# Batch 0's two attention units side by side, attention matmuls cut to the nonzero 64-wide halves

### What does this kernel compute?

```python
# x [8,8,512,64], state [8,8,32,64]: batches, heads, tokens / states, width
def attn(x, state):
    scores = 1/8 * x @ state.T                 # 512 x 32 per head
    a = exp(scores - max_row); a /= sum_row + 1e-9
    xread = a @ state                          # token read
    scores2 = 1/8 * state @ x.T                # 32 x 512 per head
    a2 = exp(scores2 - max_row); a2 /= sum_row + 1e-9
    sread = a2 @ x                             # state read
    return concatenate([xread, sread], axis=2) # 544 rows per head

def moe(x, w_in, w_out):                       # 4352 x 512, ffn 2048
    r = maximum(x @ w_in, 0)
    return (r * r) @ w_out

def moe2(x, expert_emb, tau, w1, w2):          # 8 experts, 512 -> 1024 -> 512
    # each row goes to the expert with the greatest cosine logit, scaled by its gate
    out[mask] = gate_w * (maximum(x[mask] @ w1[e], 0) @ w2[e])

out = moe2(moe(rows_of(attn(x, state)), w_in, w_out), ...)
```

### Which lines change?

Batch 0's two units alternate job by job (0, 8, 1, 9, ...); unit 1 has its own buffers, its own pair of PSUM banks and its own semaphores, all gathered in a `Lane`. Its loads no longer wait for unit 0. The first two weight transfers are issued among GpSimd's constants and not behind them, the filler matmuls are fewer (20 after jobs instead of 44), and the weight splits stand behind other jobs. The first block waits for each column group of its input and not for all. In all batches the scores (job 3) are two matmuls of 64 columns each in place of two accumulated ones of 128, the state read (job 6) streams 64 columns in place of 128, and a token read (16 to 19) contracts over the 64 partitions of its two heads, alternately the lower and the upper half, in place of all 128.

```diff
-WARM_AFTER = {0: 2, 2: 3, 3: 3, 4: 10, 5: 4, 8: 2, 10: 3, 11: 3, 12: 10, 13: 4}
-
-SPLITS_AT = {5: (0,), 10: (1,), 13: (2,), 19: (3,)}
+WARM_AFTER = {8: 2, 10: 2, 3: 2, 11: 2, 12: 10, 13: 2}
+
+SPLITS_AT = {10: (0,), 3: (1,), 15: (2,), 19: (3,)}
...
+        pair = ExitStack()
+        ctx = pair
+        x_head1 = sb("x_head1", [P, 2, S])
+        score1 = sb("score1", [P, TT, P])
+        s_blk_t1 = sb("s_blk_t1", [P, 2, P])
+        s_raw1 = sb("s_raw1", [P, D])
+        mx_1 = sb("mx_1", [P, TT * UH])
+        sm_1 = sb("sm_1", [P, TT * UH])
+        mx2_1 = sb("mx2_1", [P, 1])
+        nb2_1 = sb("nb2_1", [P, 1])
+        sm2_1 = sb("sm2_1", [P, 3])
+        pair.close()
+        ctx = first
...
+        Lane = namedtuple("Lane", "bank job_done evac unit_seq x_head score attn s_blk_t mx sm mx2 nb2 sm2")
+        lane0 = Lane(JOB, job_done, evac, unit_seq, x_head, score, attn, s_blk_t, mx, sm, mx2, nb2, sm2)
+        lane1 = Lane(YB, job_done1, evac1, unit_seq1, x_head1, score1, attn1, s_blk_t1, mx_1, sm_1, mx2_1, nb2_1,
+                     sm2_1)
+
+        def beside(a, k):
+            return isinstance(a, int) and a == 0 and UJOBS <= k < 2 * UJOBS
+
+        def lane(a, k):
+            return lane1 if beside(a, k) else lane0
+
+        def passed(a, k):
+            return 0 if isinstance(a, int) and a == 0 and k < 2 * UJOBS else UJOBS
+
         def jobs(a, k):
-            return a * BJOBS + k + 1
+            return k % UJOBS + 1 if beside(a, k) else a * BJOBS + k + 1 - passed(a, k)
 
         def x_tok_of(a, g):
             return x_tok1 if isinstance(a, int) and a == 0 and g == 1 else x_tok
 
         def evacs(a, k):
-            return a * (BJOBS // 2) + k // 2 + 1
+            return k % UJOBS // 2 + 1 if beside(a, k) else a * (BJOBS // 2) + k // 2 + 1 - passed(a, k) // 2
+
+        def chained(a, k):
+            return 0 if isinstance(a, int) and a == 0 else (a * UNITS + k // UJOBS - 1) * UNIT_SEQ
+
+        def first_steps():
+            for s in range(UJOBS):
+                for g in range(UNITS):
+                    yield g * UJOBS + s
...
-                if not (isinstance(u, int) and u == 0):
+                beside_first = isinstance(u, int) and u == 1
+                if not (isinstance(u, int) and u <= 1):
                     sp.wait_ge(sbd_ready, u)
-                sp.dma_start(s_raw[:, :], s_v[bass.ds(a, 1), g * P:(g + 1) * P, :].rearrange("a p d -> p (a d)")
-                             ).then_inc(ld_s, 16)
+                sp.dma_start((s_raw1 if beside_first else s_raw)[:, :],
+                             s_v[bass.ds(a, 1), g * P:(g + 1) * P, :].rearrange("a p d -> p (a d)")
+                             ).then_inc(ld_s1 if beside_first else ld_s, 16)
                 x_dst = x_tok_of(a, g)
...
+            def load_weights(k):
+
+                f = k // 2 * 2
+                dst = stage[:, (k % 2) * 1024:(k % 2 + 1) * 1024]
+                if k >= 2:
+                    pool.wait_ge(wlo_done, k - 1)
+                if k % 2 == 0:
+                    pool.dma_start(dst.rearrange("p (c f) -> p c f", c=CD),
+                                   win_v[:, :, f * P:(f + 2) * P]).then_inc(ld_w[0], 16)
+                else:
+                    pool.dma_start(dst.rearrange("p (f d) -> p f d", f=2), wout_v[:, f:f + 2, :]).then_inc(ld_w[1], 16)
...
+            for k in range(2):
+                load_weights(k)
             c.link(nc.gpsimd.memset(half[:, :], 0.5))
...
-                bank = PS[:, JOB + k % 2, :]
-                if not (isinstance(a, int) and a == 0 and k < 2):
-                    pe.wait_ge(evac[k % 2], evacs(a, k - 2))
+                L = lane(a, k)
+                bank = PS[:, L.bank + k % 2, :]
+                if not (isinstance(a, int) and a == 0 and k < 2 * UJOBS and k % UJOBS < 2):
+                    pe.wait_ge(L.evac[k % 2], evacs(a, k - 2))
                 if k >= UNITS * UJOBS:
                     p = k - UNITS * UJOBS
-                    last = nc.tensor.matmul(bank, s_blk[:, p // 2, (p % 2) * P:(p % 2 + 1) * P], wide[:, p // 2, :],
-                                            start=True, stop=True)
-                    last.then_inc(job_done, 1)
+                    if isinstance(a, int) and a == 0 and p % 2 == 0:
+                        last_of = p // 2 * UJOBS + UJOBS - 1
+                        pe.wait_ge(lane(a, last_of).evac[1], evacs(a, last_of))
+                    r = p % 2 * PAIR
+                    last = nc.tensor.matmul(bank, s_blk[r:r + PAIR, p // 2, p % 2 * P:(p % 2 + 1) * P],
+                                            wide[r:r + PAIR, p // 2, :], start=True, stop=True)
+                    last.then_inc(L.job_done, 1)
                     return
                 g, s = k // UJOBS, k % UJOBS
...
                 elif s == 3:
-                    pe.wait_ge(evac[0], evacs(a, k - 1))
+                    pe.wait_ge(L.evac[0], evacs(a, k - 1))
                     for t in range(TT):
                         for j in range(2):
-                            last = nc.tensor.matmul(bank[:, t * P:(t + 1) * P], x_head[:, j, t * P:(t + 1) * P],
-                                                    s_blk_t[:, j, :], start=(j == 0), stop=(j == 1))
+                            at = t * P + j * PAIR
+                            last = nc.tensor.matmul(bank[:, at:at + PAIR], L.x_head[:, j, t * P:(t + 1) * P],
+                                                    L.s_blk_t[:, j, j * PAIR:(j + 1) * PAIR], start=True, stop=True)
                 elif s == 4:
-                    pe.wait_ge(evac[1], evacs(a, k - 1))
...
                 elif s == 6:
-                    pe.wait_ge(evac[1], evacs(a, k - 1))
+                    pe.wait_ge(L.evac[1], evacs(a, k - 1))
                     for j in range(2):
                         for t in range(TT):
-                            last = nc.tensor.matmul(bank[:, j * P:(j + 1) * P], x_tok_of(a, g)[:, t, j * P:(j + 1) * P],
-                                                    score[:, t, :], start=(t == 0), stop=(t == TT - 1))
+                            last = nc.tensor.matmul(bank[:, j * PAIR:(j + 1) * PAIR],
+                                                    x_tok_of(a, g)[:, t, j * P:(j + 1) * P],
+                                                    L.score[:, t, j * PAIR:(j + 1) * PAIR],
+                                                    start=(t == 0), stop=(t == TT - 1))
...
                 for c in range(CD):
+                    if isinstance(i, int) and i == 0:
+                        pe.wait_ge(evac[c % 2], evacs(0, UNITS * UJOBS + c))
...
-                if a is not None or n == S:
+                if isinstance(b, int) and b == 0:
+                    pass
+                elif a is not None or n == S:
                     pe.wait_ge(evac[0], evacs(b, BJOBS - 2))
...
-            for k in range(BJOBS):
+            for k in first_steps():
                 job(0, k)
                 keep_warm(WARM_AFTER.get(k, 0))
+            for k in range(UNITS * UJOBS, BJOBS):
+                job(0, k)
...
+                    greatest(a, k)
+                    by_token(a, k)
+                    by_state(a, k)
...
+            def greatest(a, k):
+
+                L = lane(a, k)
+                seq = Chain(dve, L.unit_seq, chained(a, k) + 1)
+                dve.wait_ge(L.job_done, jobs(a, k))
+                seq.link(nc.vector.tensor_reduce(L.mx2[:, :], PS[:, L.bank + k % 2, :], AX, ALU.max))
+                nc.vector.tensor_scalar(L.nb2[:, :], L.mx2[:, :], -SCALE, None, ALU.mult).then_inc(nb2_ready, 1)
+
+            def by_token(a, k):
+
+                L = lane(a, k)
+                g = k // UJOBS
+                seq = Chain(dve, L.unit_seq, chained(a, k) + 2)
+                dve.wait_ge(L.evac[0], evacs(a, k))
+                seq.link(nc.vector.tensor_scalar(L.sm2[:, 1:2], L.sm2[:, 0:1], 1e-9, None, ALU.add))
+                seq.link(nc.vector.reciprocal(L.sm2[:, 2:3], L.sm2[:, 1:2]))
+                nc.vector.tensor_scalar(wide[:, g, :], wide[:, g, :], L.sm2[:, 2:3], None,
+                                        ALU.mult).then_inc(a2_ready, 1)
+
+            def by_state(a, k):
+
+                L = lane(a, k)
+                seq = Chain(dve, L.unit_seq, chained(a, k) + 4)
+                dve.wait_ge(exp_done, a * UNITS + k // UJOBS + 1)
+                at = L.attn.rearrange("p t (h n) -> p (t h) n", n=NS)
+                seq.link(nc.vector.tensor_reduce(L.sm[:, :], at, AX, ALU.add))
+                seq.link(nc.vector.tensor_scalar(L.sm[:, :], L.sm[:, :], 1e-9, None, ALU.add))
+                seq.link(nc.vector.reciprocal(L.sm[:, :], L.sm[:, :]))
+                nc.vector.tensor_tensor(at, at,
+                                        L.sm[:, :].rearrange("p (c n) -> p c n", n=1).broadcast_to([P, TT * UH, NS]),
+                                        ALU.mult).then_inc(a_ready, 1)
+                assert 4 + seq.n == UNIT_SEQ
...
+            for g in range(UNITS):
```

(100 more changed lines are left out.)

13 lines of the change are left out of this document (removed).

### What did one profiled run look like?

One profiled execution on the slowest core, in us unless ns is written; L12 is line 12 of the kernel. 1 busy time (PEld: TensorE's weight loads), 2 busy tenths in 40 slices (PEclk: granted clock), 3 DMA queues, 4 the chain that ended last, 5 costly groups with the idle time before them and its releaser, 6 DMA issues.

```text
span 1431.7 us, 23724 instructions
## 1 busy us (share of the span) xinstructions
PE 1397.9 (98%) x6869; PEld 1156.3 (81%) x6870; DVE 623.2 (44%) x1313; ACT 549.2 (38%) x908; POOL 207.7 (15%) x322
## 2 busy tenths in 40 slices
PE   8999999999999999999999999689999999999997
PEld 7788887887887887888887889678888878888886
DVE  4544445444545444444543446863222263313521
ACT  3554534534434434435344344233212253222521
POOL 2110000000000000000000000333223354324432
PEclk9999999999999999999999999799999999999999
DMA  4330000000101001001000000453111154212211
GB/s 154 101 104 16 31 16 16 29 16 26 32 2 45 15 1 45 16 0 45 15 0 30 1 30 1 162 192 104 37 44 44 38 205 162 95 44 97 95 39 39
DMA packets 66835, 78.11 MB, mean 55 GB/s; under 512 B 44624, under 2 KB 44656, under 8 KB 66672
## 3 DMA queue, kind: packets, MB, share of 16 engines
q1 hardware_dynamic: 51744, 40.39, 9.1%
q0 software_dynamic: 9984, 28.34, 5.8%
q10 hardware_dynamic: 5072, 8.93, 1.7%
HBM read 59.81 MB, written 18.89 MB: 55 GB/s over the span
## 4 chain that ended last, share of the span: by engine, by line
PE 93%; DVE 3%; ACT 1%; issue 1%; DMA 0%; POOL 0%; ACTq 0%; DVEq 0%; POOLq 0%
PE PS L540 26%; PE PS L524 26%; PE PS L633 15%; PE PS L659 14%; PE PS L644 2%; PE PS L491 2%; PE PS L506 2%; PE PS L467 2%; PE PS L615 1%; PE PS L485 1%; DVE sel_b L1167 1%; PE PS L458 1%; PE PS L500 1%; PE PS L511 0%; PE PS L496 0%
## 5 line engine op out<-in xcount | busy, mean ns | idle before, releaser
L977 DVE TENSOR_TENSOR g_lo<-relu_g,g_hi 128x512 fp32r<-128x512 f32 (+1 forms) x144 | 95.5, 663 | 401.5 <-ACT g_hi L761 401.3
L748 ACT ACTIVATE relu_g<-PS 128x512 f32<-128x512 f32 (+1 forms) x144 | 82.9, 576 | 413.9 <-PE PS L524 400.2
L540 PE MATMUL PS<-wout_hi,g_hi 128*128 128x512 f32 x544 | 227.8, 419 | 2.0 <-DVE g_lo L977 1.9
L524 PE MATMUL PS<-xt_hi,win_hi 128*128 128x512 f32 (+1 forms) x576 | 218.0, 379 | 1.5 <-DVE xt_lo L924 1.5
L524 PE MATMUL PS<-xt_hi,win_lo 128*128 128x512 f32 (+1 forms) x576 | 217.7, 378 | 0.0
L524 PE MATMUL PS<-xt_lo,win_hi 128*128 128x512 f32 (+1 forms) x576 | 217.3, 377 | 0.0
L540 PE MATMUL PS<-wout_hi,g_lo 128*128 128x512 f32 x544 | 212.9, 391 | 0.0
L540 PE MATMUL PS<-wout_lo,g_hi 128*128 128x512 f32 x544 | 212.2, 390 | 0.0
L985 DVE CUSTOM_DVE_ANT_0 junk<-y_sb,emb 128x512 bf16<-128x512 f32 x256 | 176.3, 689 | 6.3 <-DVE logit_blk L985 2.0
L633 PE MATMUL PS<-we_hi,xg_hi 128*128 (+1 forms) x312 | 126.8, 407 | 1.9 <-DVE xg_lo L1216 1.4
L524 PEld LDWEIGHTS PS<-xt_hi,win_hi 128*128 128x128 f32 x576 | 108.3, 188 | 22.6 <-DVE xt_lo L924 2.3
(11 more groups left out here) (218 smaller groups left out, 1909.2 us busy)
## 6 DMA issues: line engine op xcount, KB each, us to landing
we_raw<-in_moe_w_dram SPq DMA_DIRECT2D x28, 1024.0 KB, 5.5
moe_rows<-y_sb ACTq DMA_DIRECT2D x32, 256.0 KB, 2.2
x_tok<-in_x_dram SPq DMA_DIRECT2D x60, 128.0 KB, 2.6
y_sb<-in_moe_w_in_dram POOLq DMA_DIRECT2D x8, 512.0 KB, 3.9
y_sb<-in_moe_w_out_dram POOLq DMA_DIRECT2D x8, 512.0 KB, 3.9
emb<-in_moe_expert_emb_dram SPq DMA_DIRECT2D x1, 2048.0 KB, 11.8
x_g<-moe_rows,gather_idx POOLq DMA_INDIRECT x42, 3.4
gate_g<-gates,gather_idx POOLq DMA_INDIRECT x40, 2.3
```

The source lines that it names most:

```text
L524: last = nc.tensor.matmul(PS[:, f % 2, 0:n], w[:, c, f * P:(f + 1) * P], v[:, c, 0:n], start=(m == 0), stop=(m == 3 * CD - 1))
L540: last = nc.tensor.matmul(PS[:, YB + t, :], v[:, f % 2, t * P:(t + 1) * P], w[:, f, :], start=(f == 0 and m == 0), stop=(f == CF1 - 1 and ...
L748: nc.scalar.activation(relu_t[:, 0:n], PS[:, f % 2, 0:n], ACT.Relu).then_inc(relu_done, 1)
L977: nc.vector.tensor_tensor(g_lo[:, f % 2, 0:n], g_full[:, 0:n], g_hi[:, f % 2, 0:n].bitcast(F32), ALU.subtract).then_inc(glo_done, 1)
```

### How long did it take before?

| | before |
|---|---|
| median of three runs | 1433.01 us (1432.84 to 1433.39) |
| the profiled execution: time, span | 1433.4 us, 1431.7 us |
| TensorE busy, matmuls | 1397.9 us, 98% |
| VectorE, ScalarE, GpSimd busy | 623.2, 549.2, 207.7 us |
| TensorE's share of the chain that ended last | 93% |
| mean granted clock | 0.991 |

### What did the forecast say?

TensorE was taken to bound every full block, a chain of small steps batch 0's attention. 1433.0 less 8.3 (start), 0 (halves) and 5.3 (token reads) gave 1419.4 us; predicted 1419.5, range 1411 to 1427.

### What happened to the run time?

Run time stayed within half a per cent, down by 0.38%.

| | before | after |
|---|---|---|
| median | 1432.99 us (1432.83 to 1433.39, 6 runs) | 1428.88 us (1422.22 to 1431.04, 6 runs) |
| ratio | | 0.9962, 95% interval 0.995 to 0.9974 |
| profiled execution: time, span | 1433.4, 1431.7 us | 1431.04, 1429.3 us |
| mean granted clock | 0.991 (profiled execution) | 0.981 (profiled execution), 0.981 to 0.990 over the runs |

Faster by 0.38%, 4.1 us, outside the range of 1411 to 1427. The runs after scatter over 9 us, those of before over 0.6. The mean clock goes with the time only roughly: it is 0.990 in the run of 1422.22 us and 0.981 in that of 1431.04 us, the slowest and the profiled one, but three runs at 0.988 took 1425.39, 1429.13 and 1429.6 us.

What follows compares the result with a forecast made beforehand.

Steps and rivals of the forecast that it cites:

- the sum for the start: Batch 0's attention ahead of the first block: 13.6 + 2.5 - 1.8 - 3.5 - 2.5 = 8.3 us net gain.
- the sentence on how the time could end on the other side: Weights crowd out tokens, the clock falls in longer gaps, 64/128-row switching costs 0.2 us per pair without overlap: about 1436 us.
- 1.8 for the constants: Start: two weight transfers issued before the constants finish, each holding GpSimd 1.04 us; about 1.8 us given back.
- 13.6: Start: the second unit's 13.6 us (21.24 to 34.88) hide behind the first unit's when both run side by side.
- 3.5 for the shared queues: Start: estimate for the other unit's reductions, copies and score matmuls standing in one engine's queue; 3.5 us given back.
- 2.5 for shared transfers and splits: Start: estimate for token loads sharing the DMA with the weights, and two weight splits; 2.5 us given back.
- the pauses were to shrink by 2.5: Between batch 0's token reads and the first block: pauses, 6.0 us less two pairs at 1.14, shrink by some 2.5 us.
- 64-wide scores and state reads: Attention's halved matmuls: the weight load sets the pace, so 64 columns with the same weights gain 0 us.
- Token reads on 64 rows: Neighbouring reads partly overlap, 3 passes for 4: 0.43 us less, less switching, twice in each of 7 batches; 5.3 us gained.
- the switch: Token reads: cost of switching, set at about 0.05 us against the 0.43 us gained by overlap.

### Why was the prediction wrong, and where it was right?

**The outcome and its main cause.** The kernel went from 1432.99 to 1428.88 us where 1419.5 was forecast (1411 to 1427). The direction was right. What failed is the sum for the start, batch 0's attention ahead of the first block of the first MLP: it was to gain 8.3 us, and in the profiled execution it lost 3.2. (The piece behind the block's first group, its first twelve matmuls, started at 47.08 us for 43.88.) The main cause is the clock. TensorE's granted clock, 1.00 through the whole start before, was 0.57 from 8 to 16 us and about 0.5 from 26 to 47 us, which is the lower of its two levels; the 32 passes of the state reads, 3.5 us at full clock, took 6.72 us, and the first group 5.02 us for 2.7. With filler matmuls added in the pauses and nothing else changed, the clock stayed at 1.00, the piece behind the first group started at 37.87 us, 9.2 us earlier, and the kernel took 1423.12 us, with a scatter of 0.8 us and not of 9. So of the 9.4 us missing to the forecast, 5.8 by the medians (4.6 by the means, 1427.67 and 1423.03 us) came with the clock. The profiled execution was the slowest of six, so its stretches show the loss at its largest; one run of the changed kernel, at a mean clock of 0.990, took 1422.22 us as it was.

**The step that failed.** Each term for the start was taken from rows at full clock. A falling clock stood only in the sentence on how the time could end on the other side, without a price of its own in the sum, which is to say at nothing. The change itself was a warning: it takes 24 fillers out of 44, delays the first job by 1.8 us and has both units reach their slow steps together. TensorE then sat idle for nearly all of 5.95 to 9.49 us and again for most of 23.26 to 25.76 us, ahead of the transposed exponentials, and the clock fell each time. The reverse trial prices such a fall: taking the 44 fillers out of the kernel before costs 5.8 us (1438.99 for 1433.21), through the same drop to 0.5. Another drop can come from the gain itself: the shorter token reads lengthen the pause between their pairs. With the token reads alone put into the kernel before, and all its fillers kept, the clock of the profiled execution fell at about 36.5 us, and the first hidden group took 5.46 us for 3.01.

**The rest of the start was about right.** With the clock held, the start gained 6.0 us for 8.3, and its terms can be compared. The first job started 3.0 us later than before (9.24 for 6.24 us): 1.8 for the constants, as forecast (the last one starts at 7.10 us for 5.13), and 1.2 for the trial's own fillers. From there to the first token reads it took 21.1 us for 28.6, 7.6 gained; forecast was 13.6 less 3.5 for the shared queues and 2.5 for shared transfers and splits, 7.6 too. That the total agrees doesn't show the two estimates in it. From the first reads to the block it took 4.2 us for 6.0, 1.8 gained, where the pauses were to shrink by 2.5. This term rested on a misread row: the 1.14 us taken for a pair of reads is `x2`, the two passes of one read. Four passes take 1.72 us, so of the 6.0 only 2.6 were pauses, and not 3.7. The first group with what follows took 3.4 us for 3.0, since VectorE's split of weights from 36.16 us on, 1.23 us long, holds back the next state and TensorE waits 0.38 us for it. Without the trial's fillers the overlap may be worth about 7 us; this is an estimate, 6.0 and 1.2.

That the weights would slow the other loads was in the sum, and the runs show where. Unit 1's state took 5.61 us to land in the changed kernel. With the weight transfers put back behind the constants and all else kept, VectorE already had it 2.4 us after its issue, so it was the weights that held it and not the token loads ahead of it. That kernel took 1425.92 us, 3 us less: constants and state are early, but the first weights land at 18.03 us and hold the first split, so that a pause opens there and the clock falls in it.

**64-wide scores and state reads: right.** Forecast 0, since 16 passes of 8 columns with full weights took as long as 16 of 128. They went from 1.78 to 1.73 us. In the chain the steady part, from the end of the first group to the same output group behind all 14 pairs of reads (766.68 us with both changes), takes 719.60 us with them and 719.55 us with the token reads alone.

**Token reads on 64 rows: right in size by luck, wrong in mechanism.** Forecast was 5.3 us, from the second pass of one read beside the first of the next, three passes' time in place of four. Measured: 5.9 us (725.46 to 719.60), 0.42 for each of 14 pairs. But a pair of reads went from 1.72 to 1.06 us, less than three passes (1.29) and near two (0.86): the reads overlap nearly in full. What takes nearly half of that gain back is going to 64 rows and back, which I had put at 0.05 us: 1.06 is 0.20 more than two passes, and the twelve matmuls behind a pair go from 2.77 to 2.96 us, together 0.39, where four passes less two gave 0.86. I had the overlap at half its size and the switch at an eighth, and the two errors nearly cancel. The Trainium skill, "TensorE: Matmul & The Clock Gate", Part 3, says that matmuls on distinct row groups run at the same time; the 1.06 us here agree. The Trainium skill, "TensorEngine Tiling (Array Packing)", section "Key Properties", says that changing the tiling mode drains the engine; the 0.20 and 0.19 us around each pair fit that, and no run here separates the drain from the weight loads. In the trace the reads' own first weights are loaded only when the read starts, where they were loaded 0.23 us ahead of it before, and the next output matmul's only after the reads.

**What stays open.** With the clock held the median was 1423.12 us, 3.6 above the forecast. By the profiled executions 2.3 us of that are the start (6.0 gained for 8.3), and some 0.7 arise behind 757 us, where nothing was changed; their cause isn't known. How much the trial's fillers at the very start cost wasn't tried: by the chain they hold the first job by 1.2 us. Nor was it tried to issue the weights late and to move their first split behind the scores. By the medians alone, the fillers up to the first block are not told apart from a smaller set of fillers (1423.12 and 1423.83 us); it is the trace that shows the clock held. Why one execution of the changed kernel keeps more of its clock (1422.22 us, 0.990) and another less (1431.04 us, 0.981) isn't settled; only the profiled one has a trace. And the token reads alone with filled gaps, 1427.68 us for 1428.29, are no proof by their time: there too it is the trace that shows the clock's part.

### What carries over to other kernels?

A change that shortens a stretch bound by latency also changes how busy TensorE is in it, and the granted clock is part of the price: for each pause that the change opens or lengthens, ask what the matmuls behind it cost at half the clock, and put that into the sum. Look at the granted clock by stretch and at the scatter of the runs: here the scatter went from 0.6 to 9 us with the change and to 0.8 with the clock held, so a scatter that grows is a reason to look at the clock. Read the count in a row of the chain before its time is taken for a whole step: 1.14 us was one read and not two. And fill a pause by the pace that the fillers have there, or they delay what they are to help.

### What did the runs show of the hardware that was not expected?

- Two float32 matmuls of 512 columns on the lower and the upper 64 rows, issued one behind the other, overlap nearly in full although each is two passes: 1.06 us for 1.72. Going to 64 rows and back costs about 0.39 us a pair, nearly half of the 0.86 that the overlap gives.
- A pause of TensorE that grew from 0.56 to 1.08 us, through shorter reads and in a stretch with other pauses, came with a clock at 0.50 for about 10 us (36.5 to 46.7) in the slowest of five executions, and with a first hidden group of 5.46 us for 3.01. With the pauses filled the clock stayed at 1.00.
- The first matmuls of an execution go at half the later pace (0.23 us a pass for 0.11) while their granted clock is given as 1.00. How long they do differs: the same 52 passes took 8.85 us in one trial and 7.64 in another.
- A transfer of 32 KB, issued 0.84 us behind one of 512 KB and just ahead of a second, took 5.61 us to land; with the two large ones issued later it was there after at most 2.4.
